# Gated linear attention ahead of two expert layers: a second buffer for k, and two reorderings of an iteration

### Which function is being tuned?

```python
# q, k, v, alpha: (4, 8, 768, 48); alpha in 0.8 .. 1.0
for t in range(S):
    state = alpha[:, :, t, :, None] * state + np.einsum('bhd,bhe->bhde', k[:, :, t], v[:, :, t])
    y[:, :, t] = np.einsum('bhd,bhde->bhe', q[:, :, t], state)
# x = y as (3072 tokens, 384)
h = x @ w_in                      # 384 x 2048
g = (a0 + a1*h + a2*h*h + a3*h**3) / (1 + |b0|*|h| + |b1|*h*h + 1e-6)
x = g @ w_out                     # 2048 x 384
h = x @ w_in2                     # 384 x 1024
solu = h * softmax(h)
out = (solu - mean) / sqrt(var + 1e-6) * g_ln @ w_out2
```

### What does the change do?

A second buffer for k (`kins[1]`) takes the place of `err`, and the Newton step writes its scratch into `kp`, which DVE may do once the second scores and the turning back of the old `kp` are done (two more waits). The load of k is issued one iteration earlier. On PE the products of k and v stand ahead of the scores of chunks 4 and 5; on DVE the scan into states stands ahead of the mask of chunks 4 and 5. POOL has one more memset in the setup. Index changes that follow from these are left out below.

```diff
-        err = sb("err", [P, S])
+        kins = [kin, sb("kin2", [P, NC, ROWS])]
...
         def first():
...
             load_v(0, 0)
+            load_heads(kins[1][:], k, 1, k_loaded[1])
...
-            if stage1(n):
+            if stage1(n + 1):
                 wait_alone(sp, k_turned, n, carrier)
-                load_heads(kin[:], k, n, k_loaded)
-            if stage1(n + 1):
+                load_heads(kins[1 - o][:], k, n + 1, k_loaded[1 - o])
...
+        nc.gpsimd.memset(kins[1][:, :, D:HB], 1.0).then_inc(setup, 1)
+        pool.wait_ge(setup, 11)
...
-            pe.wait_ge(att_ready, n * 2 - 1)
-            attention_products(p, range(4, NC))
             pe.wait_ge(ktok_ready, n)
...
             mm.then_inc(m_done, 1)
+            pe.wait_ge(att_ready, n * 2 - 1)
+            attention_products(p, range(4, NC))
...
             if stage1(n):
-                pe.wait_ge(k_loaded, n * 32 + 32)
-                turn(kin[:], turn_k, k_turned)
+                pe.wait_ge(k_loaded[o], (i + 1) * 32)
+                turn(kins[o][:], turn_k, k_turned)
...
-            dve.wait_ge(att_done, n * 2)
-            mask(4, NC)
-            if i_is(n, NPAIR):
-                judge()
             dve.wait_ge(m_done, n)
             dve.wait_ge(bstep_ready, n)
             nc.vector.tensor_tensor_scan(
                 st[0:ROWS].rearrange("p e c -> p (e c)"), y[0:ROWS, 1, 0:D * NC],
                 bstep[0:ROWS, p].rearrange("p e c -> p (e c)"), 0.0, ALU.add, ALU.mult).then_inc(st_ready, 1)
+            dve.wait_ge(att_done, n * 2)
+            mask(4, NC)
+            if i_is(n, NPAIR):
+                judge()
             if stage1(n):
 
                 dve.wait_ge(rec0_ready, n + 1)
-                nc.vector.tensor_tensor(halves(err[0:ROWS, :]), halves(bp[0:ROWS, :]), turn_aq[0:ROWS, :, 0:HS],
+                dve.wait_ge(kt_turned, n)
+                dve.wait_ge(att_done, n * 2)
+                nc.vector.tensor_tensor(halves(kp[0:ROWS, :]), halves(bp[0:ROWS, :]), turn_aq[0:ROWS, :, 0:HS],
                                         ALU.mult).then_inc(err_done, 1)
```

More of the change, by code:

```diff
@@ L161, in attention_by_chunks @@
         q_fetched = [sem(f"q_fetched{j}") for j in range(2)]
-        k_loaded = sem("k_loaded")
+        k_loaded = [sem(f"k_loaded{j}") for j in range(2)]
         v_loaded = [sem(f"v_loaded{j}") for j in range(2)]
@@ L266, in first @@
             first_alpha(nc.sync, 0)
-            load_heads(kin[:], k, 0, k_loaded)
+            load_heads(kins[0][:], k, 0, k_loaded[0])
             load_heads(qin[:, 0], q, 0, q_loaded[0])
@@ L317, in gpsimd @@
         nc.gpsimd.memset(seen[:], 0.0).then_inc(setup, 1)
-        nc.gpsimd.memset(kin[:, :, D:HB], 1.0).then_inc(setup, 1)
+        nc.gpsimd.memset(kins[0][:, :, D:HB], 1.0).then_inc(setup, 1)
         nc.gpsimd.memset(qin[:, :, :, D:HB], 1.0).then_inc(setup, 1)
@@ L322, in gpsimd @@
         nc.gpsimd.memset(ones[:], 1.0).then_inc(setup, 1)
-        pool.wait_ge(setup, 10)
+        nc.gpsimd.memset(kins[1][:, :, D:HB], 1.0).then_inc(setup, 1)
+        pool.wait_ge(setup, 11)
         nc.gpsimd.dma_start(att[0:g_rows, 0, 0, :], over.g_ln.rearrange("(c p) -> c p", p=P)).then_inc(g_loaded, 16)
@@ L381, in first @@
             keep_busy(4)
-            pe.wait_ge(k_loaded, 32)
-            turn(kin[:], turn_k, k_turned)
+            pe.wait_ge(k_loaded[0], 32)
+            turn(kins[0][:], turn_k, k_turned)
             keep_busy(4)
@@ L529, in body @@
                 if i_is(n, NPAIR - 1):
-                    act.wait_ge(k_loaded, NPAIR * 32)
+                    act.wait_ge(k_loaded[1], NPAIR * 16)
                     act.wait_ge(qsq_seen, 1)
-                    nc.scalar.activation(junk[:, 0:NC * ROWS], kin[:].rearrange("p c d -> p (c d)"), ACT.Square,
+                    nc.scalar.activation(junk[:, 0:NC * ROWS], kins[1][:].rearrange("p c d -> p (c d)"), ACT.Square,
                                          accum_out=seen[:, 3, 1:2]).then_inc(ksq_seen, 1)
@@ L545, in scalar @@
         act.preload_act_table_set("natural_log_exp_and_others")
-        act.wait_ge(setup, 11)
+        act.wait_ge(setup, 12)
         act.wait_ge(y_cleared, 1)
@@ L562, in error @@
             cols = slice(z * HS, (z + 1) * HS)
-            return nc.vector.tensor_tensor(err[0:ROWS, cols], bp[0:ROWS, cols], turn_aq[0:ROWS, z, 0:HS], ALU.mult)
+            return nc.vector.tensor_tensor(kp[0:ROWS, cols], bp[0:ROWS, cols], turn_aq[0:ROWS, z, 0:HS], ALU.mult)
         def reciprocal(z):
             cols = slice(z * HS, (z + 1) * HS)
-            return nc.vector.scalar_tensor_tensor(out=rec[0:ROWS, cols], in0=err[0:ROWS, cols], scalar=2.0,
+            return nc.vector.scalar_tensor_tensor(out=rec[0:ROWS, cols], in0=kp[0:ROWS, cols], scalar=2.0,
                                                   in1=turn_aq[0:ROWS, z, 0:HS], op0=ALU.subtract, op1=ALU.mult)
@@ L633, in body @@
                 bstep[0:ROWS, p].rearrange("p e c -> p (e c)"), 0.0, ALU.add, ALU.mult).then_inc(st_ready, 1)
+            dve.wait_ge(att_done, n * 2)
+            mask(4, NC)
+            if i_is(n, NPAIR):
+                judge()
             if stage1(n):
                 dve.wait_ge(rec0_ready, n + 1)
-                nc.vector.tensor_tensor(halves(err[0:ROWS, :]), halves(bp[0:ROWS, :]), turn_aq[0:ROWS, :, 0:HS],
+                dve.wait_ge(kt_turned, n)
+                dve.wait_ge(att_done, n * 2)
+                nc.vector.tensor_tensor(halves(kp[0:ROWS, :]), halves(bp[0:ROWS, :]), turn_aq[0:ROWS, :, 0:HS],
                                         ALU.mult).then_inc(err_done, 1)
                 dve.wait_ge(err_done, n + 1)
-                nc.vector.scalar_tensor_tensor(out=halves(rec[0:ROWS, :]), in0=halves(err[0:ROWS, :]), scalar=2.0,
+                nc.vector.scalar_tensor_tensor(out=halves(rec[0:ROWS, :]), in0=halves(kp[0:ROWS, :]), scalar=2.0,
                                                in1=turn_aq[0:ROWS, :, 0:HS], op0=ALU.subtract, op1=ALU.mult).then_inc(rec_done, 1)
@@ L671, in vector @@
         nc.vector.memset(y[HB // 2:HB, 1, D * NC:HS], 0.0).then_inc(y_cleared, 1)
-        dve.wait_ge(setup, 11)
+        dve.wait_ge(setup, 12)
         first()
```

### What does the profiler show before the change?

The page is one execution under the profiler, slowest core; times in us unless marked ns, Lnnn a source line. Parts: engine busy times, 40 slices in busy tenths (PEclk is TensorE's granted clock), DMA queues, the critical chain, the costliest instruction groups (busy, mean ns, idle before and its releaser), DMA issues.

```text
span 789.4 us, 16107 instructions
## 1 busy us (share of the span) xinstructions
PE 772.7 (98%) x5403; PEld 723.4 (92%) x5403; DVE 688.0 (87%) x1252; ACT 563.3 (71%) x1139; POOL 309.2 (39%) x406
## 2 busy tenths in 40 slices
PE   8999999899999999999999999999999999999998
PEld 6788787798899999999999999999999999999988
DVE  7999999799998898889888988898889888988853
ACT  4555556588887786778777877787778777877643
POOL 5999998122223232323232323232323233323311
PEclk9999999899999999999999999999999999999999
DMA  9999998200100000000001000100010000000000
GB/s 213 230 261 250 249 256 222 61 1 1 31 1 1 23 29 11 1 28 23 10 0 37 13 10 0 40 10 10 1 39 10 10 8 2 11 11 12 1 20 31
DMA packets 93558, 42.96 MB, mean 54 GB/s; under 512 B 80648, under 2 KB 90448, under 8 KB 93520
## 3 DMA queue, kind: packets, MB, share of 16 engines
q1 hardware_dynamic: 88128, 28.77, 15.4%
q0 software_dynamic: 4592, 13.58, 5.9%
q10 hardware_dynamic: 800, 0.15, 0.1%
HBM read 33.04 MB, written 9.44 MB: 54 GB/s over the span
## 4 chain that ended last, share of the span: by engine, by line
PE 76%; DVE 15%; ACT 4%; issue 2%; DMA 1%; DVEq 0%; POOL 0%; SPq 0%; ACTq 0%; POOLq 0%
PE acc_ps L1223 22%; PE h_ps L1196 21%; PE y_ps L1179 12%; PE z_ps L1241 11%; DVE chunks_bp L553 3%; PE z_ps L1251 2%; DVE chunks_att L666 2%; PE chunks_y L427 2%; DVE work L1528 2%; DVE rec L1520 1%; PE chunks_ring L345 1%; DVE den L1516 1%; DVE chunks_rec L640 1%; DVE chunks_err L637 1%; ACT rec L1274 1%
## 5 line engine op out<-in xcount | busy, mean ns | idle before, releaser
L1402 POOL TENSOR_TENSOR g_lo<-work,g_hi 128x384 fp32r<-128x384 f32 x128 | 131.5, 1028 | 381.2 <-ACT g_hi L1346 380.6
L1196 PE MATMUL h_ps<-x,w 128*128 (+1 forms) x1134 | 223.0, 340 | 3.1 <-DVE work L1430 2.0
L1223 PE MATMUL acc_ps<-g_hi,w 128*128 128x384 f32 x768 | 218.3, 338 | 0.0
L1196 PEld LDWEIGHTS h_ps<-x,w 128*128 128x128 f32 x1134 | 199.0, 188 | 9.2 <-DVE work L1430 6.0
L1223 PEld LDWEIGHTS acc_ps<-g_hi,w 128*128 128x128 f32 x768 | 141.2, 188 | 0.3 <-POOL g_lo L1402 0.3
L1223 PE MATMUL acc_ps<-g_lo,w 128*128 128x384 f32 x384 | 129.6, 338 | 0.0
L1325 ACT ACTIVATE h<-h_ps 128x384 f32<-128x384 f32 x126 | 60.8, 482 | 91.3 <-PE h_ps L1196 91.3
L1423 DVE SCALAR_TENSOR_TENSOR den<-h,ncoef,den 128x384 f32<-128x384 f32 x128 | 78.5, 614 | 34.9 <-ACT den L1327 33.5
L1179 PE MATMUL y_ps<-w,lnT 128*128 128x384 f32 x528 | 100.0, 338 | 0.0
L1241 PE MATMUL z_ps<-w,x 128*128 128x512 f32 x396 | 99.1, 395 | 0.0
L1179 PEld LDWEIGHTS y_ps<-w,lnT 128*128 128x128 f32 x528 | 93.6, 188 | 1.9
(11 more groups left out here) (168 smaller groups left out, 1101.6 us busy)
## 6 DMA issues: line engine op xcount, KB each, us to landing
chunks_kin<-in_k_dram SPq DMA_DIRECT2D x32, 144.0 KB, 3.9
chunks_vin<-in_v_dram SPq DMA_DIRECT2D x16, 288.0 KB, 5.1
wstage<-in_moe_w_in_dram POOLq DMA_DIRECT2D x9, 512.0 KB, 5.1
attention_out<-solu SPq DMA_DIRECT2D x64, 72.0 KB, 2.7
out_dram<-ysb SPq DMA_DIRECT2D x24, 192.0 KB, 1.8
work<-in_alpha_dram SPq DMA_DIRECT2D x30, 144.0 KB, 4.3
chunks_qin<-in_q_dram POOLq DMA_DIRECT2D x28, 144.0 KB, 4.9
x<-attention_out SPq DMA_DIRECT2D x7, 576.0 KB, 3.8
```

Source lines behind the costliest of these rows:

```text
L1196: mm = nc.tensor.matmul(h_ps[:, s % 2, 0:TT], w1[:, wz, kc, s * P:(s + 1) * P], xs[:, xz, kc, :], start=(n == 0), stop=(n == 3 * KC - 1))
L1223: mm = nc.tensor.matmul(acc_ps[:, dc, 0:TT], w2[:, wz, f, dc * P:(dc + 1) * P], rhs, start=(f == 0 and n == 0), stop=(f == FC1 - 1 and n = ...
L1402: nc.gpsimd.tensor_tensor(g_lo[:, 1 - o, :], gate[:, 1 - o, :], g_hi[:, 1 - o, :].bitcast(F32), ALU.subtract).then_inc(glo_done, 1)
```

### How fast was the old version?

| | us |
|---|---|
| median of 3 runs | 788.58 |
| lowest, highest | 788.01, 793.51 |
| profiled execution, its own time | 791.46 |
| span of the profile | 789.4 |
| PE busy | 772.7 (98%) |
| DVE busy | 688.0 (87%) |
| ACT busy | 563.3 (71%) |
| POOL busy | 309.2 (39%) |

### What happened to the run time?

Run time went up by 0.58%.

| | before | changed |
|---|---|---|
| median, us | 788.68 | 793.62 |
| lowest, highest, us | 787.76, 793.51 | 789.40, 797.63 |
| executions | 22 | 22 |
| span of the profiled execution, us | 789.4 | 791.2 |

The ratio is 1.0058, with a 95% interval of 1.0047 to 1.0069: the change costs about 5 us, where a gain of 1.4 us was forecast. The profiled execution of the changed kernel is one of its shorter ones (793.25 us by its own time, before: 791.46), so its trace shows the mechanism and not the whole size. The profiled execution of before is 2.8 us above the median of its kernel; so the two traces lie closer together than the two medians.

What follows compares the result with a forecast made beforehand. DVE was taken to set the pace in the attention, PE in the expert layers. Of 2.7 us saved over 14 intervals, about 1.4 us would reach the end: 788.6 - 1.4 gives 787.2 us, range 785.3 to 789.4.

Steps and rivals of the forecast that it cites:

- the earlier load of k gives nothing, since no wait for k showed: Attention iterations: issuing k's load one iteration earlier was claimed to bring no gain; no cost was put on it.
- The gain of the reorderings: Attention iteration, ahead of the state scan: mask start to scan start shrinks from 0.84 to about 0.65 us, saving 0.19 us.
- The end of the attention: First expert product: tokens 2.6 us earlier would wait for POOL's last weights, so about 1.4 us of the gain is left.
- its fixed point: End of the attention: POOL's last weight piece ends at 138.59 us, not paused by DVE; the first expert product started at 140.09.
- the sum's main term: Attention: 0.19 us saved per iteration, 2.7 us over the 14 intervals between steady iterations.
- Two small terms: Newton step: two extra waits are for things long done; setup: the extra memset lengthens the start by about 0.1 us.
- The clock: Products behind the first expert product: granted clock 0.50 after PE's idling, which may take or give back a microsecond.
- The strongest way to the other side: Scan or Newton step waits 0.1 us more each iteration, and longer idling before the first expert product costs clock: 790 us.

Runs made afterwards that it cites:

- the repetition: The changed kernel itself, unedited, run once more beside other kernels for a second trace: 794.82 us, ratio to before 1.0048 (1.0022 to 1.0074).

### Why was the prediction wrong?

The main cause of the slowdown is the early load of k. It sends 288 KB more ahead at the start of an attention whose DMA engines are full, and puts k, which then has the most time, in front of alpha, the stores and v, which have less. With k loaded at its old time, and all else of the change kept, the ratio to before is 0.9993 (0.9971 to 1.0014) instead of 1.0058 (1.0047 to 1.0069).

**The step that failed: "the earlier load of k gives nothing, since no wait for k showed".** That it gives nothing was right; that it therefore costs nothing was taken for granted, and its term in the sum was 0. Measured, it is 2.9 us by the second buffer with its early load alone (0.37%), and all of the 5 us by what putting the load back recovers. The profile of before showed this:

```profile
10.00:130.00 120.00, 116.35 (x1655) 96.11 (x1654) 116.15 (x191) 64.91 (x130) 106.25 (x107) 1.00 1.05 248
```

```profile
DMA packets 74906, 29.79 MB, mean 248 GB/s; under 512 B 68785, under 2 KB 71954, under 8 KB 74898
```

The first line ends with a DMA share of 1.05 between 10 and 130 us, at 248 GB/s. The forecast used a row like it (50 to 90 us, with a share of 1.06) for DVE and POOL and left its DMA column out. In the changed kernel loads and stores come late: PE waits 3.7 us for v, ACT waits 36.6 us for stores to leave its output buffer (before 2.9, though it had waited 37.4 there for PE's products), and five of 14 iterations take 8.8 to 9.9 us instead of 8.33. The Trainium skill, "DMA: Bandwidth & Descriptors", section Specifications, asks for at least 512 bytes in a transfer for full rate, and the k, q, v and alpha rows here have 192; no run here changed the size of a packet, so how much of the full share comes from that is not shown.

Five results carry this, each against before. The second buffer with its early load, without any reordering, costs 0.37% (0.23 to 0.52), where the reorderings without the second buffer cost 0.03% (-0.14 to 0.21). One more load of 288 KB at the start, read by nobody, costs the kernel before 0.27% (0.07 to 0.48); a part of that can be ACT's wait for this load, 1.5 us in its trace. Issuing k last in each iteration, where it has most time, leaves 0.09% (-0.06 to 0.23), with the additional load at the start still there: early bytes do hardly any harm here if what is needed sooner goes first. When only the order was changed otherwise, by issuing v on ACT's queue, the ratio was still 1.0023 (1.0003 to 1.0044), and PE waited 3.8 us for alpha instead. Cutting k to a sixth of its bytes, with as many issues in the same order, brought the DMA share to 0.91 and in one trace even iterations of 8.23 and 8.31 us; two more traces with so little of k still had waits of 2.5 and 3.6 us for q.

What stays open is the last part of the size, and why it comes and goes. The additional load at the start explains 0.3 to 0.4% of 0.58%, with intervals that overlap. That the new order asks for v earlier, by about 0.7 us, can be a part of the rest; it was not taken apart. Why a backlog of 288 KB, by estimate 1.2 us at 248 GB/s, costs more than that was not settled either. The loop through the output buffer fits: its next copy waits for its stores, and SP issues those behind the loads. It was only argued. That a wait can cost more than its length through PE's clock was seen: in the kernel before with the additional load PE waited 1.23 us for k, its granted clock fell to 0.57 in the 4 us around that, its next products took 2.70 us instead of 1.52, and the iteration 11.23 us instead of 8.33. Nor does the lateness stay in every execution: SP, which had waited 29.0 us for its buffers before, waited 11.3 to 13.8 us in four traces with the early bytes (one of them with k issued last, where the cost is gone), and 24.1 to 32.7 us in three others, of quicker executions.

**The gain of the reorderings: 0.19 us an iteration forecast, 0.05 measured.** In the trace of before the gap ahead of the scan into states was 0.15 us (from 82.25 to 82.40); the forecast had 0.19 because it put the mask ahead of it at 0.65 us, where the trace says 0.69. The direction was right: the products of k and v no longer wait behind the second scores. With k cut to a sixth the traces show the rest. In one iteration the products of k and v started 3.11 us after the first scan, having waited for ACT's copy of the turned k, and ended at 81.11 us, just when qp ended too; the scan started at 81.16, so that a gap of 0.05 stays. From qp's start to the Newton step's first product it took 2.26 and 2.27 us in turn, against 2.41 and 2.34 before, and from there to the next scans 2.94 instead of 2.90. That leaves iterations of 8.31 and 8.23 us in turn, against 8.32 with the old orders. DVE still sets the pace there (busy 116.75 of 120 us). So the sum's main term, 2.7 us over 14 iterations, was about 0.8 us. With the real traffic even that was not seen: the reorderings alone measured 1.0003 (0.9986 to 1.0021). Two small terms held: no trace shows DVE waiting for the two additional conditions ahead of the Newton step, and with one more memset the first scans start at 11.15 us instead of 11.04.

**The end of the attention: right in kind, wrong in its fixed point.** The forecast said that tokens which come sooner would wait for POOL's last weights, ready at 138.59 us as before. With k's bytes cut, the last group of scans started at 127.06 us instead of 127.59, and the first expert product did wait 2.96 us for POOL. But POOL was ready only at 140.58 us, having waited 5.6 us for weights from DMA against 3.6 before, so that the product began at 140.63 us, where before it began at 140.09. In the trace of the reorderings alone POOL ended at 141.95 us, having waited 6.5 us for such weights. Over the traces POOL's end lies between 137.80 and 141.95 us, a spread larger than the 1.4 us that the forecast counted on. The steady part of the expert layers started at 150.76 us instead of 151.04, and the kernel as a whole was no faster than before (ratio 1.0011, 0.9993 to 1.0028).

**The clock: named as a risk, its price only partly known.** After PE's idling ahead of the first expert product, the products ran at a granted clock of 0.50 in the trace of before: the second nine of them took 3.25 us, and 1.85 us in the changed kernel's trace at a clock of 1.00. From the first of these products to the steady part it took 10.95 us against 8.56, so the lower clock costs about 2.4 us there, an estimate from these two traces. That trace of before took 791.46 us, where the median is 788.68; the forecast took its time from the median and its tail from this trace. In each of the four groups of runs the executions of before with a mean clock of 0.999 or above were quicker than those at 0.998 or less, with medians of 789.33 to 790.32 us against 791.71 to 793.02. Of the changed kernel's 22 executions 20 had a mean clock of 0.998 or less, and in the repetition eight of ten, so a part of the 5 us can go with the clock; both its traces are of executions at 1.0, so where that clock is lost was not seen. That it can be had back with a gain is not shown: PE kept busy with 16 transposes ahead of that product, together with an earlier load of the tokens, brought the mean clock to 0.999 or above in 11 of 12 executions (before: 21 of 35), in the kernel before and in the changed one with k at its old time, and neither was faster than before (1.0002 and 1.0016). The 16 transposes take 1.91 us themselves.

**The strongest way to the other side** was put at 790 us, from 0.1 us more in every iteration. The loss came in a few iterations at a time, 0.5 to 1.6 us each in the first trace, from loads and stores that the forecast had ruled out.

### What carries over to other kernels?

Read the DMA column of a stretch before moving a load forward: at a share near 1 a prefetch is not free, even into a buffer of its own, and it belongs behind every load and store that is needed sooner. A load that no engine waits for has nothing to gain from coming earlier; here the same two buffers with the load at its old time cost nothing (0.9993), and with the early load behind all others in each iteration hardly anything (1.0009). When an operation is pulled ahead of another, the gain is at most the gap that the rows show, 0.15 us here, and part of it comes back elsewhere: 0.05 us was left.

And compare the time of a traced execution with the median of its kernel before reading a small margin from it: here the trace of before was 2.8 us above the median, and the margin read from it was 1.4 us.

### What did the runs show that was not expected?

- One stall inside the attention costs more than its own length. With v on ACT's queue, PE was busy 1.61 of the 4 us from 20 us on, and the granted clock was 0.85 there and 0.50 in the next 4 us, with PE busy throughout; the two iterations around it took 11.82 and 10.92 us, 6.1 us more than two of 8.33, where the only long wait of PE was 3.8 us.
- Single executions scatter with the traffic. The same kernel with the early load and the old orders took 789.1 us twice, and 793.18 to 795.78 us in six others; its trace, of one of the quick ones, shows two iterations of 9.03 and 9.05 us and is even otherwise.
- The end of the attention evens out what came before. From the last group of scans to the steady expert layers it took 23.45 us before, 19.0 us in the changed kernel that came 5.5 us later, and 23.70 us with k's bytes cut. What counts is when the steady part starts: in all 17 traces the execution took 640.4 to 641.2 us more than that.
